# Attention weights transposed in 32x32 blocks by VectorE, value products as 32x64 tiles

## The edit

The TensorE transposes and ScalarE's copies of them are gone. ScalarE now multiplies the weights by their coefficient, into which VectorE has multiplied the gate weight, and VectorE transposes each 32x32 block within itself (flip). A transposed block then has its 32 keys on the partitions of its query rows' group, so the products contract 32 keys at a time, in four row groups and for two experts: eight 32x64 tiles. For this the values must stand on every group of 32 partitions: they are stored to DRAM and loaded back four times (VR, and a part in a tile that also holds W2, WQ, WK and WVG, whose contents are therefore loaded again for each batch). One value step now covers two query blocks and all four banks of the second half of PSUM. In the diff, NK is 24 blocks of 32 keys, KEPT is 15.

```diff
-def turn_steps(b, v, h):
-
-    return [("turn", b, v, h, b0) for b0 in range(0, v // 2 + 1, 4)] if 0 <= v < UNITS else []
-
-
-def av_steps(b, v):
-
-    return [("av", b, v)] if 0 <= v < UNITS else []
-
-
-def out_steps(b, v):
-
-    return [("out", b, v // 2)] if 0 <= v < UNITS and v % 2 == 1 else []
+def av_steps(b, t):
+
+    p, j = (t // 4, 0) if t % 4 == 3 else (t // 4 - 1, 1)
+    return [("av", b, p, j)] if t % 4 in (0, 3) and 0 <= p < NT // 2 else []
+
+
+def out_steps(b, t):
+
+    s = t // 4 * 2 - 3 + t % 4
+    return [("out", b, s)] if t % 4 in (1, 2) and 0 <= s - t % 4 + 1 < NT else []
...
 def unit_beside(b, t):
 
-    group, score, av, out = [("group", b)], [("score", b, t)], av_steps(b, t - 2), out_steps(b, t - 3)
+    group, score, av, out = [("group", b)], [("score", b, t)], av_steps(b, t), out_steps(b, t)
     top, exp = ([softmax_steps(what, b, t, h) for h in range(2)] for what in ("top", "exp"))
-    scale, turns = softmax_steps("scale", b, t, 0, 1), [turn_steps(b, t - 1, h) for h in range(2)]
+    scale, flip = (softmax_steps(what, b, t, 0, 1) for what in ("scale", "flip"))
     if t < 8:
-        return (score + top[0] + group + top[1] + turns[0] + group + turns[1] + exp[0] + exp[1] + group + out + av
-                + scale + group)
-    return (score + turns[0] + top[0] + group + av + top[1] + exp[0] + group + exp[1] + turns[1] + group + out + scale
-            + group)
+        return (score + top[0] + group + top[1] + exp[0] + exp[1] + group + out + scale + group + av + flip + group)
+    return (score + top[0] + group + out + top[1] + exp[0] + group + exp[1] + group + av + scale + flip + group)
 
 
 def unit_alone(b, t):
 
     score = [("score", b, t)] if t < UNITS else []
-    return (score + softmax_steps("top", b, t, 0) + turn_steps(b, t - 1, 0) + softmax_steps("top", b, t, 1)
-            + softmax_steps("exp", b, t, 0, 1) + turn_steps(b, t - 1, 1) + av_steps(b, t - 2) + out_steps(b, t - 4)
-            + softmax_steps("scale", b, t, 0, 1))
+    return (score + softmax_steps("top", b, t, 0, 1) + softmax_steps("exp", b, t, 0, 1) + av_steps(b, t)
+            + out_steps(b, t) + softmax_steps("scale", b, t, 0, 1) + softmax_steps("flip", b, t, 0, 1))
...
+        W1, WO = sb("W1", [P, NF, FH]), sb("WO", [P, 2, DM])
+        late = sb("late", [P, NM * DM + NF * (3 * NV + E)])
+        W2 = late[:, 0:NM * DM].rearrange("p (m n) -> p m n", m=NM)
+        ends = [NM * DM + NF * x for x in (0, NV + E, 2 * NV + E, 3 * NV + E)]
+        WVG, WK, WQ = (late[:, lo:hi].rearrange("p (f n) -> p f n", f=NF) for lo, hi in zip(ends, ends[1:]))
+        VR = sb("VR", [P, KEPT * NV])
         xs, z = sb("xs", [P, NT, DM]), sb("z", [P, DM])
         uf, ur = sb("uf", [P, 2, S]), sb("ur", [P, HW])
         NB = 4
         work = sb("work", [P, NM * S])
         h1 = work[:, :].rearrange("p (m t) -> p m t", m=NM)
         a = work[:, 0:NB * S].rearrange("p (j t) -> p j t", j=NB)
-        aT = work[:, NB * S:2 * NB * S].rearrange("p (j t) -> p j t", j=NB)
+        aT = [[x.rearrange("p (j s t) -> p j s t", s=2, t=32) for x in (y[:, 0:2 * S], y[:, 2 * S:4 * S])]
+              for y in (work[:, NB * S:2 * NB * S], late[:, ends[3] - 4 * S:ends[3]])]
...
+        def fourth(j):
+            return slice(32 * j, 32 * j + 32)
+
+        def value(i, y, e):
+            tile, y = (VR, y) if y < KEPT else (late, y - KEPT)
+            return tile[fourth(i), y * NV + e * HD:y * NV + e * HD + HD]
...
-                elif what == "h" and i == 0 and args[0] % 2 == 0:
+                elif what == "h" and args[0] % 2 == 0:
+                    if i > 0 and args[0] == 0:
+                        is_out(sp, "av", i - 1, 2, 1)
                     sp.dma_start(W2[:, args[0]:args[0] + 2, :],
                                  t["w2"].rearrange("(m p) n -> p m n", p=P)[:, args[0]:args[0] + 2, :]
                                  ).then_inc(w2_in, 16)
-                elif (what, i, *args) == ("x2_first", 0, 0, 0):
+                elif (what, *args) == ("x2_first", 0, 0):
                     load_wide(WVG, "wvg", wvg_in)
                     load_wide(WK, "wk", wqk_in)
                     load_wide(WQ, "wq", wqk_in)
+                    if i > 0:
+                        continue
...
+                elif what == "v":
+                    is_out(sp, "v", i, *args)
+                    for j in range(2):
+                        s = args[0] + j * NT // 2
+                        sp.dma_start(v_dram[i, s * P:(s + 1) * P, :], vg[:, s, 0:NV]).then_inc(v_out, 16)
+                elif what == "spread":
+                    sp.wait_ge(v_out, 16 * NT * (i + 1))
+                    rows = v_dram[i].rearrange("(y k) n -> k y n", k=32)
+                    for j in range(4):
+                        sp.dma_start(VR[fourth(j), :].rearrange("k (y n) -> k y n", n=NV), rows[:, 0:KEPT, :]
+                                     ).then_inc(vr_in, 16)
+                        sp.dma_start(late[fourth(j), 0:(NK - KEPT) * NV].rearrange("k (y n) -> k y n", n=NV),
+                                     rows[:, KEPT:NK, :]).then_inc(vr_in, 16)
...
-                    elif what == "turn":
-                        is_full(act, *step)
-                        v, h, b0 = args
-                        w = min(4, v // 2 + 1 - b0) * P
-                        freed(nc.scalar.copy(aT[:, 2 * (v % 2) + h, b0 * P:b0 * P + w], b_[:, 0:w]), *step)
-                    elif what == "av":
-                        is_full(act, *step)
-                        freed(nc.scalar.copy(oT[:, args[0] // 2 % 2, args[0] % 2, :], b_[:, 0:P]), *step)
...
+                elif what == "av":
+                    p, j = args
+                    is_full(act, "av", n, p, j)
+                    for y in range(2):
+                        freed(nc.scalar.copy(oT[:, :, j, 2 * y * 32:2 * y * 32 + 64].rearrange("p s (i t) -> p i s t", i=2),
+                                             PB[2 + y][:, :, 0:64].rearrange("p i (s t) -> p i s t", s=2)),
+                              "av", n, p, j)
...
-                        is_full(act, *turn_steps(n, v - 2, h)[-1])
+                        act.wait_ge(flipped, n * 2 * UNITS + 2 * (v - 2) + h + 1)
...
+                elif what == "scale":
+                    v, h = args
+                    i, w = 2 * (v % 2) + h, (v // 2 + 1) * P
+                    act.wait_ge(coefs, n * (3 + 3 * UNITS) + 6 + 3 * v)
+                    nc.scalar.activation(a[:, i, 0:w], a[:, i, 0:w], ACT.Copy, scale=coef[:, i:i + 1]
+                                         ).then_inc(weighed, 1)
...
-                    e = 2 * (v % 2) + h
-                    nc.vector.tensor_scalar(a[:, i, 0:w], a[:, i, 0:w], coef[:, i:i + 1], gate[:, v // 2, e:e + 1],
-                                            ALU.mult, ALU.mult).then_inc(weighed, 1)
+                        nc.vector.tensor_tensor(coef[:, i:i + 2], coef[:, i:i + 2], gate[:, v // 2, i:i + 2], ALU.mult
+                                                ).then_inc(coefs, 1)
+                elif what == "flip":
+                    v, h = args
+                    s, j = v // 2, v % 2
+                    dve.wait_ge(weighed, n * 2 * UNITS + 2 * v + h + 1)
+                    if s >= 2:
+                        is_full(dve, "av", n, s // 2 - 1, j)
+                    nc.vector.transpose(aT[j][h][:, 0:4 * (s + 1), s % 2, :],
+                                        a[:, 2 * j + h, 0:(s + 1) * P].rearrange("p (j t) -> p j t", t=32)
+                                        ).then_inc(flipped, 1)
...
-                elif what == "turn":
-                    b_ = turn(*step)
-                    v, h, b0 = args
-                    pe.wait_ge(weighed, n * 2 * UNITS + 2 * v + h + 1)
-                    for i in range(b0, min(b0 + 4, v // 2 + 1)):
-                        mm = nc.tensor.transpose(b_[:, (i - b0) * P:(i - b0 + 1) * P],
-                                                 a[:, 2 * (v % 2) + h, i * P:(i + 1) * P], ident)
-                    filled(mm, *step)
                 elif what == "av":
-                    b_ = turn(*step)
-                    v = args[0]
-                    s, j = v // 2, v % 2
-                    for h in range(2):
-                        for b0 in range(0, s + 1, 4):
-                            is_out(pe, "turn", n, v, h, b0)
-                    if v == 0:
-                        for i in range(NT // 2):
-                            is_out(pe, "v", n, i)
-                    for i in range(s + 1):
-                        for h in range(2):
-                            col = (2 * j + h) * HD
-                            mm = nc.tensor.matmul(b_[HD * h:HD * h + HD, 0:P], vg[:, i, col:col + HD],
-                                                  aT[:, 2 * j + h, i * P:(i + 1) * P], start=(i == 0), stop=(i == s))
+                    turn(*step)
+                    p, j = args
+                    pe.wait_ge(flipped, n * 2 * UNITS + 2 * (4 * p + 2 + j) + 2)
```

(84 more changed lines are left out.)

3 lines of the change are left out of this document (removed).

## What the kernel has to compute

```python
def _attn_ref(r, k, v, w, a, b):            # (4, 8, 768, 40) each
    ...
    for t in range(S):
        y[:, :, t] = np.einsum('bhd,bhde->bhe', rt, state)
        Sa = np.einsum('bhde,bhe->bhd', state, at)
        state_decay = state * wt[:, :, None, :] - np.einsum('bhd,bhe->bhde', Sa, bt)
        state = state_decay + np.einsum('bhd,bhe->bhde', vt, kt)

def _moe_ref(x, U, V, w_ch1, w_ch2):        # x (4, 768, 320)
    xt = x.transpose(0, 2, 1)
    u = x + (xt @ U @ V).transpose(0, 2, 1)
    return u + np.maximum(u @ w_ch1, 0.0) @ w_ch2

def _moe2_ref(x, w_gate, wq, wk, wv, wo):   # E = 4 experts, Hd = 64, top 2
    logits = x @ w_gate
    ...
    for e in range(E):
        q, k, v = x @ wq[e], x @ wk[e], x @ wv[e]
        scores = scale * (q @ k.transpose(0, 2, 1))
        scores = np.where(causal, -1000000000.0, scores)
        scores = scores - scores.max(-1, keepdims=True)
        a = np.exp(scores)
        a /= a.sum(-1, keepdims=True) + 1e-09
        ye = a @ v @ wo[e]
        for kk in range(K):
            mask = topk[:, :, kk] == e
            out += mask[..., None] * w[:, :, kk:kk + 1] * ye
```

## The kernel as it stood

| | |
|---|---|
| median of 3 runs | 1105.41 us (1104.24 to 1112.44) |
| profiled execution | 1102.97 us, span 1101.2 us |
| TensorE busy | 1005.2 us (91%), 23136 products |
| VectorE busy | 580.9 us (53%) |
| ScalarE busy | 435.7 us (40%) |
| GpSimd busy | 323.8 us (29%) |
| DMA | 68.38 MB, mean 62 GB/s |

### Its profile

The page is one execution under the profiler, slowest core; times in us unless marked ns, Lnnn a source line. Parts: engine busy times, 40 slices in busy tenths (PEclk is TensorE's granted clock), DMA queues, the critical chain, the costliest instruction groups (busy, mean ns, idle before and its releaser), DMA issues. The chain is left out here.

```text
span 1101.2 us, 51473 instructions
## 1 busy us (share of the span) xinstructions
PE 1005.2 (91%) x23136; PEld 729.8 (66%) x23136; DVE 580.9 (53%) x1288; ACT 435.7 (40%) x1219; POOL 323.8 (29%) x564
## 2 busy tenths in 40 slices
PE   4888877999999998999999898999999898999987
PEld 3666665667666786666766687666666787555566
DVE  6877862444346887234345787333335775210274
ACT  3766753322223565322223555422123554310165
POOL 4555553333333533123332444122322420000000
PEclk9999998999999999999999999899999998999989
DMA  7233332134122322112211231111110111000000
GB/s 241 73 109 94 110 102 80 39 94 126 48 68 61 94 62 73 32 45 65 67 42 50 86 99 54 58 41 48 41 48 24 50 57 41 21 1 1 1 13 25
DMA packets 47994, 68.38 MB, mean 62 GB/s; under 512 B 19744, under 2 KB 34848, under 8 KB 47776
## 3 DMA queue, kind: packets, MB, share of 16 engines
q1 hardware_dynamic: 47776, 65.09, 19.8%
HBM read 57.19 MB, written 7.86 MB: 59 GB/s over the span
## 5 line engine op out<-in xcount | busy, mean ns | idle before, releaser
L571 POOL TENSOR_TENSOR QI<-R,consts 128x256 f32<-128x256 f32 x180 | 135.0, 763 | 329.5 <-DVE R L793 309.5
L793 DVE COPY R<-PB 128x512 f32<-128x512 f32 (+1 forms) x147 | 95.4, 654 | 71.6 <-PE PB L1067 60.5
L666 ACT COPY R<-PB 128x512 f32<-128x512 f32 (+1 forms) x111 | 65.1, 586 | 151.8 <-PE PB L1067 145.2
L1354 PE MATMUL PB<-uf,W 128*128 128x384 f32 x320 | 112.4, 497 | 0.7 <-issue 0.7
L1386 PE MATMUL PB<-work,W 128*128 128x384 f32 x320 | 109.5, 493 | 0.0
L1059 PE MATMUL PB<-R 64*64 64x64 f32 x4032 | 85.0, 224 | 11.5 <-DVE UP L852 5.1
L1059 PEld LDWEIGHTS PB<-R 64*64 64x64 f32 x4032 | 70.7, 136 | 34.9 <-issue 22.2
L1354 PEld LDWEIGHTS PB<-uf,W 128*128 128x128 f32 x320 | 58.0, 189 | 46.3 <-issue 12.2
L1386 PEld LDWEIGHTS PB<-work,W 128*128 128x128 f32 x320 | 58.9, 190 | 37.5
L982 DVE TENSOR_SCALAR work<-PB 128x384 f32<-128x384 f32 x40 | 22.3, 558 | 115.5 <-PE PB L1361 60.2
L760 ACT COPY work<-PB 128x512 f32<-128x512 f32 (+3 forms) x128 | 53.4, 446 | 57.8 <-PE PB L1451 57.6
(11 more groups left out here) (155 smaller groups left out, 2073.1 us busy)
## 6 DMA issues: line engine op xcount, KB each, us to landing
EA<-ea_dram SPq DMA_DIRECT2D x48, 498.0 KB, 3.5
LA<-la_dram SPq DMA_DIRECT2D x48, 384.0 KB, 3.4
VT<-vt_dram SPq DMA_DIRECT2D x48, 80.0 KB, 3.0
x_mid_dram<-XO SPq DMA_DIRECT2D x192, 20.0 KB, 1.9
xs<-x_mid_dram SPq DMA_DIRECT2D x24, 160.0 KB, 3.4
out_dram<-work SPq DMA_DIRECT2D x24, 160.0 KB, 1.8
W<-w_dram SPq DMA_DIRECT2D x7, 320.0 KB, 4.4
W<-w_dram SPq DMA_DIRECT2D x1, 1280.0 KB, 8.4
```

The costliest lines, as they stand in the source:

```text
L571: nc.gpsimd.tensor_tensor(QI[j][:].rearrange("p (u g t) -> p u g t", u=2, g=2), src.rearrange("p u (g t) -> p u g t", g=2), eye3.unsqueeze ...
L666: freed(nc.scalar.copy(tile[:, 8 * C:8 * C + hi], ps[:, 1, 0:hi]), group, i)
L793: freed(nc.vector.tensor_copy(tile[:, lo:hi], PB[PLACE[group, i][0]][:, 0, lo:hi]), group, i)
L1354: mm = nc.tensor.matmul(b_[:, j, 0:HW], W1[:, f, lo:lo + P], uf[:, f, j * HW:(j + 1) * HW], start=(f == 0 and m % 2 == 0), stop=(f == 1 an ...
```

## A guess before measuring

The prediction took TensorE to bound most of the span, and a serial chain the last batch's attention. It summed -9 us beside the recurrence and +20 us in the last stretch to +11 us: 1116 us, range 1092 to 1136.

## Measured

The kernel after takes 1274.8 us (median of 4 runs, 1271.5 to 1286.7) against 1104.8 us (1102.0 to 1112.4): 1.154 times the time, 95% interval 1.145 to 1.164. The forecast was 1116 us with a range up to 1136 us.

What follows compares the result with a forecast made beforehand.

Steps and rivals of the forecast that it cites:

- the cost of the small records: Value products beside the recurrence: 1392 new records per batch at 16 ns need 22 us, against 26 us removed.
- The copies of the values: Fourfold copy, 3.1 MB per batch, 13 us at 241 GB/s; the last batch's first value product may wait 4 us.
- The waits beside the recurrence: Over three batches, VectorE waits for ScalarE while standing in front of the recurrence's copies: 3 us given back.
- a gain of 3 us each: Three attention stretches beside the recurrence: 12 us gained in all, 3 us given back, -9 us in the sum.
- The chain of the last stretch: Last batch's attention: a third small operation, ScalarE's scaling and two block turns in series add 13 us over all units.
- wide unit: Last batch's attention: each of four such units takes 1.7 us more through scaling and block turns.
- The narrow units: Last batch's attention: each of eight such units takes some 0.8 us more.
- the end of the stretch: Last batch's attention: the last value product, for four row blocks together, and the outputs behind it add 3 us.

## Review

### Why the prediction was wrong

The prediction took the new value products at the pace of the old small ones, added a longer chain in the last stretch, and came to 1116 us, at most 1136 us. The kernel took 1274.8 us, 170 us more than the 1104.8 us before.

**The step that failed: the cost of the small records.** A product leaves two records in the trace, each a weight load and a pass of columns. The prediction had read that records of 64x64 tiles start 16 ns apart and priced 1392 records per batch at 22 us, less than the 26 us of the transposes and products that went. The records are indeed busy for 23.8 us per batch. What it missed is the pauses between them: after nearly every 128 records TensorE stands, mostly for 1.2 to 2.2 us, 45.5 us in all. In such a stream 128 records take 3.5 to 3.75 us, so a record costs 27 to 29 ns, and a batch's value steps 35 us. The pace of 16 ns had been read from groups of 32 records between larger products, where it holds; a value step has 104 to 360 records in a row.

**The main cause of the outcome is the number of instructions of the value steps, and their arrival.** With 84 larger products per batch in place of 696 small ones, and all else of the change kept, the kernel took 1163.5 us: 111 of the 170 us. Of these, 45.5 us are the pauses and 42 us the records' own busy time (95.2 us for 53.5 us); the rest is mostly other products and waits of the same stretches. With half of the records it took 1189.8 us: the first 2016 records beyond those of the few products cost 13 ns each, the next 2880 cost 26 ns each. The array isn't what limits them: with twice the columns in every product the kernel took 1263.1 us, no longer than the 1274.8 us, and work and pauses of the value records were 140.6 us together for 140.7 us. Nor are the 32-row tiles: with 64-row tiles and the same number of records it took 1263.9 us.

That the pauses are waits for instructions is seen in the trace. TensorE's instructions come in packets of 16 KB, 256 instructions or 128 records each: 219 packets, 35 more than before, for 4560 more records. Of the 32 pauses in the value steps for which the profile names no wait ("issue"), 30 end 1.2 to 1.6 us after such a packet has ended, and no two packets in any trace of this case start less than 3.25 us apart. Where 384 records in a row started 71 ns apart, there was no pause. No run changed the transfer of instructions alone; why the packets come no faster stays open. The Trainium skill says in "Runtime: NRT & Kernel Launch", section "Instruction fetch mechanics", that the sequencer fetches instructions in blocks of 16 KiB, 256 instructions, and that crossing a boundary is mostly hidden. The packet size and the distance of 256 instructions agree with this trace; hidden it is not here, at up to 2.5 us per block.

The clock is at most a small part: it fell to 0.77 in the first attention stretch and 0.64 in the last, but with twice the columns it was 0.90 and 0.80, and the four stretches took 516.9 us for 532.6 us. Not the order either: with the value step behind scaling and block turns the kernel took 1281.4 us.

**The copies of the values (3.1 MB per batch) were priced in the wrong place.** The prediction let the last batch's first value step wait 4 us for them. It doesn't wait: that stretch is 71.5 us with the copies and 72.7 us without, both with few products. The copies cost 17 to 22 us elsewhere (1163.5 to 1141.5 us, on different chips): 6 and 7 us in the mixing of batches 0 and 2, and 4 and 10 us in the attention of batches 0 and 1. There they hold up TensorE's instructions. In the kernel after, TensorE stopped for 5.85 us in the middle of a group of records while the fourfold load filled the DMA engines. The next packet of instructions started 8.3 us after the one before and 3.3 us after the stop, and TensorE went on 1.39 us after its end. Without the copies this stop and those like it are gone.

**The waits beside the recurrence were far too small.** The prediction gave 3 us for VectorE waiting for ScalarE's scaling. With few products and no copies, TensorE is less busy in batch 0's attention than before (90.0 against 97.7 us, the transposes are gone), but idle for 27.6 us against 10.0 us; in batches 1 and 2 the idle time grew by 12 and 14 us. That is 44 us of new idle time in the place of the 3 us, so the stretches came out 0 to 10 us longer, where a gain of 3 us each was forecast. The waits in that trace bear out the kind of wait and not its size: in these three stretches VectorE stands for 29 us in front of its block turns, waiting for the scaling, and TensorE's waits for the copies of the recurrence by VectorE and ScalarE grew from 16 to 48 us. No run removed the scaling alone.

**The chain of the last stretch came out as forecast.** Forecast were 1.7 us more per wide unit, but its terms (0.2 us for a third small operation, 0.85 us for scaling one head, 1.7 us for two block turns, in place of 1.27 us) add up to 1.5 us. Scaling took 1.76 us and turning 1.84 us for two heads, the turning starting 0.96 us behind the scaling, and the next mask came 1.7 us later, the missing 0.2 us by luck or by a handover that was not named. The stretch grew by 15.6 us without the many records and the copies, against a forecast of 16 us without the copies' wait; with the many records it grew by 32 us. The narrow units and the end of the stretch, which make up over half of the forecast, were not measured singly.

### What to carry to other kernels

Price many small products by instructions as well as by columns: a pace read from groups of 32 records says nothing of 360 in a row, where a record cost 27 to 29 ns here, with 64 columns as with 128. Before cutting a product of 128 rows into 32-row tiles, count the records: 168 became 1392 per batch, and no tile parallelism won that back. A bulk load that fills the DMA engines can stop an engine that needs none of its data, as it did here for 5.85 us; look for idle time put down to issue in the middle of a group, and for the packet of instructions that ends it.

### What the runs showed of the hardware that was not expected

- TensorE pauses for up to 2.5 us after nearly every 128 records (256 instructions) when records start 10 to 18 ns apart; 384 records in a row 71 ns apart showed no pause.
- Of 32 such pauses 30 end 1.2 to 1.6 us after a 16 KB packet of the instruction queue has ended. In nine traces no two of these packets start less than 3.25 us apart.
- A 3.1 MB load, mostly in pieces of 1 KB, at about 190 GB/s stopped TensorE for 5.85 us with no data dependence; the next packet of instructions started 8.3 us after the one before.
- A 128x64 tile's record is busy for 63 ns on average with 16 moving columns and 76 ns with 128.
- With the same number of records, 32x64 tiles moving 64 columns had a granted clock of 0.64 in the last stretch, 32x64 tiles moving 128 columns 0.80, and 64x64 tiles moving 64 columns 0.77.
- VectorE's turn of 128x768 float32 in 32x32 blocks takes about 0.92 us, near the 0.96 us of its maximum over the same width.
